# Expert layer of a routed attention chain: slots of 64 rows instead of 128

**Trace summary.** One profiled execution on the slowest core, in us unless ns is written; L12 is line 12 of the kernel. 1 busy time (PEld: TensorE's weight loads), 2 busy tenths in 40 slices (PEclk: granted clock), 3 DMA queues, 4 the chain that ended last, 5 costly groups with the idle time before them and its releaser, 6 DMA issues.

```text
span 694.3 us, 15450 instructions
## 1 busy us (share of the span) xinstructions
PE 682.3 (98%) x5169; PEld 507.5 (73%) x5170; DVE 303.3 (44%) x915; ACT 285.6 (41%) x865; POOL 98.8 (14%) x140
## 2 busy tenths in 40 slices
PE   9999999999999999999989999999999999999997
PEld 7988867787777777775647777767777677776774
DVE  5845997178943898236476111211112111121111
ACT  4844796258853688325512222232222322223220
POOL 3410001000100001000033111221112111121113
PEclk9999999999999999999999999999999999999999
DMA  8794128232362114100153161710612760001001
GB/s 181 164 223 111 41 58 224 59 69 61 92 186 66 35 28 138 59 0 33 39 218 114 41 240 52 265 60 30 242 46 74 271 248 30 31 30 53 31 30 39
DMA packets 86787, 69.59 MB, mean 100 GB/s; under 512 B 69166, under 2 KB 69694, under 8 KB 86736
## 3 DMA queue, kind: packets, MB, share of 16 engines
q1 hardware_dynamic: 79136, 44.73, 22.9%
q0 software_dynamic: 7600, 24.19, 10.5%
HBM read 118.12 MB, written 11.27 MB: 186 GB/s over the span
## 4 chain that ended last, share of the span: by engine, by line
PE 97%; DVE 2%; issue 1%; DMA 1%; POOL 0%; ACT 0%; DVEq 0%; POOLq 0%
PE bank L1337 23%; PE bank L1348 22%; PE bank L826 9%; PE bank L822 5%; PE bank L747 5%; PE bank L920 5%; PE bank L905 4%; PE bank L787 4%; PE bank L876 4%; PE bank L847 3%; PE bank L760 3%; PE bank L718 2%; PE bank L725 2%; PE bank L1320 1%; PE bank L714 1%; PE bank L852 1%
## 5 line engine op out<-in xcount | busy, mean ns | idle before, releaser
L1337 PEld LDWEIGHTS bank<-pt,stage_b 128*128 128x128 f32 x1344 | 155.0, 192 | 10.0 <-issue 10.0
L1348 PE MATMUL bank<-w_all,raw_all 128*128 x352 | 158.2, 592 | 0.0
L1337 PE MATMUL bank<-pt,stage_b 128*128 128x128 f32 x1344 | 156.9, 275 | 0.0
L1818 ACT ACTIVATE raw_all<-bank 128x512 f32<-128x512 f32 x44 | 26.3, 597 | 213.6 <-PE bank L1337 213.6
L1348 PEld LDWEIGHTS bank<-w_all,raw_all 128*128 128x128 f32 x352 | 63.6, 191 | 63.6 <-issue 63.6
L2417 DVE TENSOR_SCALAR raw_all<-bank,p_slot 128x512 f32 x21 | 15.8, 751 | 208.6 <-PE bank L1348 208.6
L639 POOL DMA_INDIRECT out_dram<-raw_all,idx_out x25 | 37.6, 1505 | 246.5 <-DVE raw_all L2417 229.6
L826 PE MATMUL bank<-stage_b,w_all 128*128 128x288 f32 x256 | 68.5, 413 | 0.1
L1527 ACT ACTIVATE pr<-sm,negmax_a 96x80 f32<-96x80 f32 (+1 forms) x168 | 59.7, 359 | 0.7 <-DVE negmax_a L1870 0.6
L826 PEld LDWEIGHTS bank<-stage_b,w_all 128*128 128x128 f32 x256 | 46.4, 190 | 12.3 <-issue 1.0
L1516 ACT COPY w_sb<-bank 128x256 f32<-128x256 f32 (+5 forms) x93 | 38.0, 422 | 26.0 <-PE bank L876 24.5
(11 more groups left out here) (231 smaller groups left out, 883.5 us busy)
## 6 DMA issues: line engine op xcount, KB each, us to landing
w_sb<-in_moe_w_dram SPq DMA_DIRECT2D x19, 2048.0 KB
w_all<-in_moe_w_dram SPq DMA_DIRECT2D x19, 2048.0 KB
w_sb<-in_moe_w_dram POOLq DMA_DIRECT2D x12, 512.0 KB, 5.0
w_all<-in_moe_w_dram POOLq DMA_DIRECT2D x12, 512.0 KB, 4.6
mixture_rows<-y_sb SPq DMA_DIRECT2D x16, 256.0 KB, 2.1
raw_all<-in_q_dram SPq DMA_DIRECT2D x28, 144.0 KB
raw_all<-in_k_dram SPq DMA_DIRECT2D x28, 144.0 KB
v_dil<-in_v_dram SPq DMA_DIRECT2D x42, 80.0 KB, 3.5
```

The source lines that it names most:

```text
L1337: last = pe.matmul(ps[half][:, f * P:(f + 1) * P], w1_sb[:, 0, c * F + at:c * F + at + P] if buf is None else w1_fix[:, c, at:at + P], xT[ ...
L1348: last = pe.matmul(ps[5], hidT[:, half * HALF + n * P:half * HALF + (n + 1) * P], w2_sb[:, bass.ds(buf, 1), half, n * D:(n + 1) * D].rearr ...
```

**Starting point.**

| what | value |
|---|---|
| median of the runs | 694.53 us |
| span of the profiled execution | 694.3 us |
| TensorE (PE) matmuls busy | 682.3 us (98%) |
| VectorE (DVE) busy | 303.3 us (44%) |
| ScalarE (ACT) busy | 285.6 us (41%) |
| GpSimd (POOL) busy | 98.8 us (14%) |
| first layer of the expert part, L1337, share of the chain that ended last | 23% |
| second layer, L1348, the same | 22% |
| L1348 matmul records | 352 |
| VectorE copies of w1 halves, L1843 | 21, mean 1228 ns |
| ScalarE copies of w1 halves, L1516 | 21, mean 1898 ns |
| ScalarE relu, L1818, 128x512 | 44, mean 597 ns |

**Task.**

```python
# x: (B, S, D) from the mixture; w1: (E, D, F); w2: (E, F, D)
logits = x @ w_gate                        # (B, S, E)
local_gate = sigmoid(x @ w_local)
for b in range(B):
    prev_e = -1
    for s in range(S):
        fresh_e = argmax(logits[b, s])
        e = fresh_e if s == 0 or local_gate[b, s] < 0.5 else prev_e
        prev_e = e
        p = softmax(logits[b, s])
        h = np.maximum(x[b, s] @ w1[e], 0.0)
        out[b, s] = p[e] * (h @ w2[e])
```

**Modification.** Slots have 64 rows; up to 43 can be used instead of up to 25. Rows are gathered in two indirect transfers of quarter rows per slot, laid out (with the mixture's columns stored in a permuted order) so that VectorE's transpose in 32x32 blocks yields the operand for TensorE; the turn on TensorE is gone. In the first layer the turned rows are now the stationary operand, 32 columns wide, and the weights move through it 256 columns at a time, in four column tiles of the array; its result has tokens on partitions, and VectorE turns it in blocks after the relu. The second layer uses two column tiles of 64. Both w1 and w2 of a slot are copied to a fixed place, half by VectorE and half by ScalarE, so TensorE loads no addresses in its loop. On TensorE a slot is hidden(s), output(s - 1). The routing stage finds quarter rows and half rows in place of rows. The core of the diff:

```diff
-SLOTS = (B * S + EF * (P - 1)) // P
+SLOT, UNIT = 64, 32
+PIECES_X = P // UNIT
+SLOTS = (B * S + EF * (SLOT - 1)) // SLOT
 NBUF = 3
 LT = B * NT
-HALF = F // 2
+NF = F // P
+DW = D // 2
 XBUF = 4
 RING = XBUF * ((SLOTS + 1) // XBUF + 1)
-TPW = (B * S) // P
+TPW = (B * S) // SLOT
 
...
+        w1_fix = carve(raw_all, 0, NC, F)
+        w2_fix = carve(stage_b, 0, NF, D)
+        x_all = carve(qT[0], 0, XBUF, 2 * P)
+        x_slot = qT[1][:, 0:2 * P]
+        xT = [qT[1][:, (1 + i) * 2 * P:(2 + i) * 2 * P] for i in range(2)]
+        hid = kT[0][:, 0:2 * F // PIECES_X]
+        hidT = kT[1][:, 0:2 * F // PIECES_X]
+        y_all = carve(sm[0], 0, 2, DW)
...
                     pool.wait_ge(x_copied, s - XBUF + 1)
-                pool.indirect_dma_start(out=x_all[:, s % XBUF], out_offset=None, in_=xs,
-                                        in_offset=bass.IndirectOffsetOnAxis(ap=idx[:, 0, s:s + 1], axis=0)
-                                        ).then_inc(x_first if s == 0 else x_gathered, 16)
-
-
-
-            rows = out.rearrange("b s d -> (b s) d")
+                for u in range(2):
+                    pool.indirect_dma_start(out=x_all[:, s % XBUF, u * P:(u + 1) * P], out_offset=None, in_=pieces_of_rows,
+                                            in_offset=bass.IndirectOffsetOnAxis(ap=idx[:, s, u:u + 1], axis=0)
+                                            ).then_inc(x_first if s == 0 else x_gathered, 16)
...
                 gather(s)
             for s in range(SLOTS):
-                if s + XBUF <= SLOTS:
+                if s + XBUF < SLOTS:
                     gather(s + XBUF)
                 if s == 0:
                     pool.wait_ge(index_ready, 1)
                 pool.wait_ge(ff_moved, s + 1)
-                pool.indirect_dma_start(out=rows, out_offset=bass.IndirectOffsetOnAxis(ap=idx_out[:, s:s + 1], axis=0),
-                                        in_=y_ring[s % 2], in_offset=None, bounds_check=B * S - 1,
+                pool.indirect_dma_start(out=halves, out_offset=bass.IndirectOffsetOnAxis(ap=idx_out[:, s:s + 1], axis=0),
+                                        in_=y_all[:, s % 2, :], in_offset=None, bounds_check=2 * B * S - 1,
                                         oob_is_err=False).then_inc(out_stored[s % 2], 16)
-            pool.wait_ge(x_first, 16)
-            pool.wait_ge(x_gathered, 16 * SLOTS)
+            pool.wait_ge(x_first, 32)
+            pool.wait_ge(x_gathered, 32 * (SLOTS - 1))
             pool.wait_ge(out_stored[0], 16 * ((SLOTS + 1) // 2))
...
             x_free(pe, m, a, use, t, late if a is not None else 0)
-            n = D * nq // P
+            k = PIECES_X * nq // P
             for p in range(PAIR_E):
+                by_piece = wo_sb[:, p, :].rearrange("x (b c l) -> x c b l", b=NC, c=PIECES_X)
                 for r in range(0, P, nq):
-                    c0 = r // nq * n
-                    last = pe.matmul(X[r:r + nq, 0:n], OT[:, p, T0[t]:T0[t] + nq], wo_sb[:, p, c0:c0 + n],
+                    c0 = r // nq * k
+                    last = pe.matmul(X[r:r + nq, 0:k * P].rearrange("x (c b l) -> x c b l", c=k, b=NC),
+                                     OT[:, p, T0[t]:T0[t] + nq], by_piece[:, c0:c0 + k],
                                      start=(p == 0), stop=(p == PAIR_E - 1))
...
+            def hidden(s, w):
+                if isinstance(s, int):
+                    pe.wait_ge(ffw_first, PIECES * 16)
+                pe.wait_ge(xT_moved, s + 1)
+                if w is w1_fix:
+                    pe.wait_ge(h_moved, s)
...
                 for c in range(NC):
...
-                    last = pe.transpose(ps[4][:, c * P:(c + 1) * P], x[:, c * P:(c + 1) * P], ident[:, :])
-                last.then_inc(xT_done, 1)
-
-            def hidden(s, half, buf):
-                if half == 0:
...
-                        pe.wait_ge(ffw_loaded, pe.value_load(tab_i[0:1, 3, bass.ds(s, 1)], min_val=32,
-                                                             max_val=32 * (SLOTS - NBUF)))
-                if buf is not None:
-                    pe.wait_ge(w1_fixed[half], s)
-                for f in range(4):
-                    for c in range(NC):
-                        at = half * HALF + f * P
-                        last = pe.matmul(ps[half][:, f * P:(f + 1) * P],
-                                         w1_sb[:, 0, c * F + at:c * F + at + P] if buf is None else w1_fix[:, c, at:at + P],
-                                         xT[:, c * P:(c + 1) * P], start=(c == 0), stop=(c == NC - 1))
-                last.then_inc(h_done[half], 1)
...
-            def output(s, half, buf, first=False):
...
+                    if w is w1_fix and c % 2 == 0:
+                        pe.wait_ge(w1_fixed[c // 2], s)
+                    by_piece = w[:, c, :].rearrange("x (b j l) -> x j b l", b=NF, j=PIECES_X)
+                    for u in range(2):
+                        for j in range(PIECES_X):
+                            last = pe.matmul(ps[u][j * UNIT:(j + 1) * UNIT, 0:F // PIECES_X].rearrange("x (b l) -> x b l", b=NF),
+                                             x[:, (u * NC + c) * UNIT:(u * NC + c + 1) * UNIT], by_piece[:, j],
+                                             start=(c == 0), stop=(c == NC - 1))
+                    if c % 2 == 1:
+                        last.then_inc(h_done[c // 2], 1)
...
+            def output(s, w):
+
+                pe.wait_ge(hidT_moved, s + 1)
+                if w is w2_fix:
                     pe.wait_ge(ff_moved, s)
-                for n in range(4):
-                    last = pe.matmul(ps[5], hidT[:, half * HALF + n * P:half * HALF + (n + 1) * P],
-                                     w2_sb[:, bass.ds(buf, 1), half, n * D:(n + 1) * D].rearrange("p o n -> p (o n)"),
-                                     start=(half == 0 and n == 0), stop=(half == 1 and n == 3))
-                if half == 1:
-                    last.then_inc(ff_done, 1)
...
-            turn_x(0, True)
...
-            def slot(s):
-                buf, prev = weights_of(s), weights_of(s - 1)
-                hidden(s, 0, buf)
-                output(s - 1, 1, prev)
-                turn_x(s + 1)
-                hidden(s, 1, buf)
-                output(s, 0, buf)
-            slot(1)
-            slot(2)
...
+            hidden(0, w1_sb[:, 0, :].rearrange("x (c f) -> x c f", c=NC))
+            hidden(1, w1_fix)
+            output(0, w2_sb[:, 0].rearrange("x a (c d) -> x (a c) d", d=D))
+            hidden(2, w1_fix)
+            output(1, w2_fix)
             pe.wait_ge(table_ready, 1)
             used = slots_used(pe)
             with pe.Fori(NBUF, used) as s:
-                slot(s)
-            end = last_slot(pe)
-            output(end, 1, weights_of(end))
+                hidden(s, w1_fix)
+                output(s - 1, w2_fix)
+            output(last_slot(pe), w2_fix)
...
+        def buffer_of(eng, s):
+            return eng.value_load(tab_i[0:1, 0, bass.ds(s, 1)], min_val=0, max_val=NBUF - 1)
+
+        def weights_loaded(eng, s):
+
+            if isinstance(s, int) and s < NBUF:
+                return ffw_first, PIECES * 16 * (s + 1)
+            return ffw_loaded, eng.value_load(tab_i[0:1, 3, bass.ds(s, 1)], min_val=32, max_val=32 * (SLOTS - NBUF))
+
+        def fix_w1(eng, copy, s, half):
+            buf = buffer_of(eng, s)
+            loaded, least = weights_loaded(eng, s)
+            eng.wait_ge(loaded, least)
+            if not (isinstance(s, int) and s == 1):
+                eng.wait_ge(h_done[half], s)
+            copy(w1_fix[:, 2 * half:2 * half + 2, :],
+                 w1_sb[:, bass.ds(buf, 1), :].rearrange("p o (c f) -> p (o c) f", c=NC)[
+                     :, 2 * half:2 * half + 2, :]).then_inc(w1_fixed[half], 1)
+
+        def fix_w2(eng, copy, s, half):
+            buf = buffer_of(eng, s)
+            loaded, least = weights_loaded(eng, s)
+            eng.wait_ge(loaded, least)
+            eng.wait_ge((ff_half, ff_done)[half], s)
+            copy(w2_fix[:, 4 * half:4 * half + 4, :].rearrange("p c d -> p (c d)"),
+                 w2_sb[:, bass.ds(buf, 1), half, :].rearrange("p o n -> p (o n)")).then_inc(w2_fixed[half], 1)
...
+            def relu(s):
+                act.wait_ge(h_done[1], s + 1)
+                act.wait_ge(hidT_moved, s)
+                nc.scalar.activation(hid.rearrange("x (n u l) -> x u n l", n=NF, u=2),
+                                     bank[0][:, :].rearrange("x (u f) -> x u f", u=2)[:, :, 0:F // PIECES_X].rearrange(
+                                         "x u (n l) -> x u n l", n=NF), ACT.Relu).then_inc(h_moved, 1)
...
+            with act.Fori(NBUF, used) as s:
+                copy_x(s)
+                relu(s - 1)
+                fix_w1(act, act_copy, s, 1)
+                fix_w2(act, act_copy, s - 1, 1)
...
+            def turn_x(s):
+                if isinstance(s, int) and s == 0:
+                    dve.wait_ge(x_first, 32)
```

(202 more changed lines are left out.)

149 lines of the change are left out of this document (56 added, 93 removed).

**Predicted.** TensorE was taken to bound the slot loop, with VectorE's pace against it: 40 slots at 7.4 us make 296 us, 22 less than 318, and the shorter routing stage gives about 1 us. The forecast was 669 us, range 648 to 706.

**Outcome.** The edit cost 5.0% of the run time.

The changed kernel takes 730.15 us (median of four runs, 729.02 to 731.8); the kernel before took 695.31 us beside it (694.36 to 696.18). The ratio is 1.0502, its 95% interval 1.0476 to 1.0528. The forecast was 669 us.

What follows compares the result with a forecast made beforehand.

Steps and rivals of the forecast that it cites:

- TensorE's part: Slot loop: each layer of a 64-row slot takes about 3.5 us, a slot 7.0; 40 slots 280 us, 38 less.
- The reading that two and four column tiles overlap: TensorE's two layers: column tiles run at the same time, so each layer takes what a half took, about 3.5 us.
- the reduced padding and the removed turns: Slot loop on TensorE: 38 us less, 28 of void rows and 10 of turns.
- VectorE's chain: Between two outputs: turn hid, two loads, copy w2, three loads, move; 3 to 5 us against 3.5 of hidden.
- its own sum: Whole kernel: 22 us less in the slots and about 1 us from the routing stage, forecast 669 us.
- The way to the other side: Slot loop: value loads run one after another, VectorE's turn grows to 8.4 us, kernel 712 us; slower 0.17.
- The start: Routing stage ahead of the first slot: it gets shorter, which gives about 1 us.

**Why the prediction was wrong.**

The kernel was forecast to become faster, 669 us, and became slower, 730.15 us, outside of the range of 648 to 706. The main cause of the measured outcome is a wait that the change makes on VectorE's sequencer: between the end of one output of the second layer and the start of the next it loads five table values into registers, at 0.72 us each one after another, and TensorE stands still for 1.2 us in each slot, 43.6 us in all. The period of a 64-row slot is 8.44 us with it. With the same loads, three of the five merely placed ahead of VectorE's wait for the output, it is 7.20 us and the kernel takes 686.01 us; with one more load in the chain it takes 757.49 us.

**TensorE's part: right in kind, 15 us too low.** The prediction took 3.5 us for each layer of a slot, 7.0 for both, and 40 slots, so 280 us for TensorE alone. Measured, where TensorE alone is the limit: 7.20 us and 41 slots, 295 us, against 318 before. The reading that two and four column tiles overlap, drawn from short runs of narrow products, held. So the reduced padding and the removed turns are worth 23 us, and not 38.

**VectorE's chain: the step that failed.** The prediction named the chain (turn of the hidden rows, two loads, copy of w2, three loads, move), put it at "3 to 5 us against 3.5 of hidden" and took 7.4 us for a slot, so 3.9 us for the chain, without a row for that figure. The chain is 4.8 us, from the end of one output at 504.2 to the start of the next at 509.08: five loads are 3.6 us of it, the move 0.5, the rest hand-overs, while the turn and the copy run beside the loads. The rows at hand bounded a load only between 0.5 us (1.04 us of idle ScalarE for two) and 1.0 us (1.96 us between the starts of two instructions of VectorE with two loads and a loop branch between them). By these the five loads are an estimated 2.6 to 4.9 us and the chain, with the 1.2 us that are not loads, 3.8 to 6.1; the prediction stood at the bottom of that, and 1 us more in 41 slots turned the gain into a loss. Nor does its own sum give its number: 694.5 less 22 less 1 is 671.5, and 669 was forecast.

The way to the other side in the prediction (the loads run one after another, VectorE's turn grows to 8.4 us, 712 us) named the right loads and met the measured period to 0.04 us, in part by luck. It let VectorE's whole turn grow by its seven loads, but with all seven kept and three of them moved the period was 7.20 us: their place decides, not their number. With 41 slots for 40 and the slower start its 712 us would have been about 726.

**What was not it.** Cutting VectorE's copy of w2 to a sixteenth left the time at 730.75 us, and leaving out one of the two gathers of each slot gave 728.67 (the first kernel leaves out part of the second layer, the other half of the columns of x). The new data work and the doubled gathers fit beside TensorE. The granted clock was 1.00 from 380 to 700 us, in nearly all slots.

**The start: wrong sign.** About 1 us was to be won by a shorter routing stage; 4.7 us were lost ahead of the first slot. The tables have 44 columns in place of 26, and one product over them took VectorE 1.07 us where it had taken 0.70. Another part is shown by a run: the change also removed GpSimd's wait for the ranks (the tokens' places in their slots), its products then ran beside two tiny steps of VectorE, and those took 1.54 us each in place of 0.18. With the wait put back the first slot started 1.5 us sooner, measured from the same products ahead of the routing. The page "SBUF — State Buffer" of the Trainium skill, section "Who interferes with whom", says that VectorE in a two-port mode and GpSimd share a pair of ports, and whoever issues first holds it for its whole instruction; the trace agrees, as GpSimd's product started 0.15 us ahead and both ended within 0.04 us of each other; which mode the steps ran in, no trace here shows. About 0.9 us of the 4.7 was there at 335 us already, ahead of the routing, and was not traced further; nor was what is left.

**What the idea is worth.** With four of VectorE's seven table loads of a slot left out and the value of a fifth kept in a register, the wait for the ranks back, and at the end the scatters overlapped and TensorE kept busy ahead of the last output, the kernel takes 678.97 us, 2.3% less than before. Of the 17.1 us between the two profiled spans, 18.7 us come from the slots (318.2 to 299.5 us) and 1.8 are lost ahead of them. How much of it is padding and how much the turns was only worked out and not measured apart: 22 slots of 128 are 2816 rows and 41 of 64 are 2624, 7% fewer; the turns stood at 0.44 us in each of 22 slots.

**What to carry to other kernels.**

When a loop's pieces are halved, everything in it that has a fixed cost per turn doubles its share. Register loads, waits on loaded counts and branches don't show as busy time. Count them in the chain that releases the bounding engine, at the spacing of their records; the idle time that the profile puts down to "issue" shows only what no data work covers (2.24 us here for 3.6). Load such values before the engine waits for the result it works on, carry them in a register, or let an engine whose loop is unrolled tell by a plain semaphore.

When one chain decides between two forecasts, add it up instruction by instruction, register loads included, and take both ends of each price through the sum before choosing.

**What the runs showed of the hardware.**

- A table value load on VectorE's sequencer: a record of 0.30 us, 0.70 to 0.73 us from one to the next with the register work and the bounds assertion between them. Three in a row keep that spacing; their records don't overlap. ScalarE's TENSOR_LOAD records had a median of 0.28 us.
- Four column tiles of 32 with 256 columns in float32: 64 records in 3.59 us of the chain, 56 ns each, though each record lasts about 380 ns. Two tiles of 64: 32 records in 3.60 us. In the order that sends four records in a row to one tile it was 3.73 us of busy time for 3.66.
- A gap of 2.5 us on TensorE was followed by 32 records at a mean granted clock of 0.69; a gap of 4.9 us, in the changed kernel, by 5.80 us for the same records.
- Two VectorE steps on 20 elements lasted as long as the GpSimd product beside them (1.54 us for 0.18). Three VectorE products of 128x512 took 4.52 us beside GpSimd's products and 1.63 us without them.
- VectorE's w1 copy had a mean of 1362 ns in the changed kernel and 1229 ns in the last; with one gather fewer it was 1370 ns, and its cause is open.
